# First feed-forward product started between the last attention groups of the front

## The edit

- TensorE: the tail of the front is reordered. The scores of group 7 go ahead of the attend of group 2. The part of the first product that contracts pair 0 goes between the transposes of group 4 and the attend of group 3; pairs 1 to 3 follow behind the last attend, each behind its own wait. Of the identity matmuls in the tail six are left.
- The two heads' outputs of an attend now stand in the same 64 columns of PSUM, one head in the lower 64 partitions and one in the upper, so that ScalarE copies them in one instruction. Groups 4 and 5 get banks 5 and 2.
- For groups 4 to 7 ScalarE writes the rounded high part of x straight out of PSUM, and VectorE makes the low part from PSUM and that high part.
- GpSimd normalises groups 5, 6 and 7 ahead of the splits of groups 2 and 3. VectorE puts the pieces of w_in between the last sums. ScalarE runs the exps of groups 6 and 7 back to back, ahead of the copy for group 3.
- Two loads of pieces of w_in are issued earlier.

```diff
--- before.py
+++ after.py
@@ -235,7 +235,7 @@
         wout_loaded = sems("wout_loaded", 4)
         wout_high, wout_split = sem("wout_high"), sem("wout_split")
         x_high, x_split = sem("x_high"), sem("x_split")
-        first_x_high, first_x_split = sem("first_x_high"), sem("first_x_split")
+        first_x_split = sem("first_x_split")
         h_ready, tanh_ready, g_ready, g_high, g_split, used = (sem(n) for n in (
             "h_ready", "tanh_ready", "g_ready", "g_high", "g_split", "used"))
         acc_done, acc_copied = sem("acc_done"), sem("acc_copied")
@@ -282,7 +282,8 @@
             return grouped((6, 3)[g % 2] if g < FIRST else 6)
 
         def psO(g):
-            return grouped((7, 4)[g % 2] if g < FIRST else 6)
+            bank = (7, 4, 7, 4, 5, 2, 7, 4)[g] if g < FIRST else 6
+            return banks[:, bank, 0:GT].rearrange("p (g c) -> p g c", g=GB)
 
         psH = [banks[:, i, 0:TB] for i in (0, 1)]
         acc = [banks[:, 2 + i, :] for i in range(ST)]
@@ -466,13 +467,13 @@
             for u in range(PAIRS):
                 load_v(sp, u, first_v_loaded[u])
             load_win(0)
+            load_win(1)
             load_qk_unit(PAIRS)
             load_wout(0)
-            load_win(1)
             load_qk_unit(PAIRS + 1)
+            load_win(2)
             load_v_unit(PAIRS)
             load_wout(1)
-            load_win(2)
             load_v_unit(PAIRS + 1)
             load_wout(2)
             load_win(3)
@@ -634,10 +635,12 @@
                                             in_=pair[st][:], in_offset=None).then_inc(scattered, 16)
 
             constants(0)
-            for j in range(3, FIRST + 3):
-                normalise(j - 3)
-                if 6 <= j < 6 + FIRST // 2:
-                    split_x(j - 6)
+            for g in range(FIRST):
+                normalise(g)
+                if g in (3, 4):
+                    split_x(g - 3)
+            split_x(2)
+            split_x(3)
 
             def pieces(s):
                 if (g := begun(s, LAG_SCORE + 2)) is not None:
@@ -734,11 +737,8 @@
                 act.wait_ge(attended, g + 1)
 
                 wait(act, h_ready, FC * (n - 1))
-                for h in range(2):
-                    rows = slice(h * D, (h + 1) * D)
-                    last = act.copy(xraw[rows, n % 2, kk, a, :].rearrange("p (g c) -> p g c", g=GB),
-                                    psO(g)[rows, :, h * WINDOW:(h + 1) * WINDOW])
-                last.then_inc(x_copied, 1)
+                act.copy((xraw if g < FIRST // 2 or g >= FIRST else xh)[:, n % 2, kk, a, :].rearrange("p (g c) -> p g c", g=GB),
+                         psO(g)).then_inc(x_copied, 1)
 
             def high_w_out(c):
                 act.wait_ge(wout_loaded[c // 4], 16)
@@ -748,13 +748,20 @@
             load_k(act, 0, (1, GB, 2 * GB), first_qk_loaded[0])
             for u in range(1, PAIRS):
                 load_k(act, u, parts(u)[0], first_qk_loaded[u])
-            for j in range(FIRST + 5):
-                if 1 <= j < FIRST + 1:
-                    exp(j - 1)
-                if 4 <= j < FIRST + 4:
-                    copy_pT(j - 4)
-                if 5 <= j:
-                    copy_x(j - 5)
+            for g in range(FIRST - 2):
+                exp(g)
+                if g >= 3:
+                    copy_pT(g - 3)
+                if g >= 4:
+                    copy_x(g - 4)
+            exp(FIRST - 2)
+            exp(FIRST - 1)
+            copy_pT(3)
+            for g in range(4, FIRST):
+                copy_pT(g)
+                copy_x(g - 2)
+            copy_x(FIRST - 2)
+            copy_x(FIRST - 1)
 
             def pieces(s):
                 if (g := begun(s, LAG_SCORE + 1)) is not None:
@@ -986,7 +993,17 @@
                 dve.wait_ge(sum_padded, g + 1)
                 dve.reciprocal(rr[:, g % 4, :], rse[:, g % 4, :]).then_inc(inverted, 1)
 
-            for j in range(FIRST + 3):
+            def first_w_in_high(c):
+                cols = slice(c * P, (c + 1) * P)
+                dve.wait_ge(win_loaded[0], 16)
+                dve.tensor_copy(win_h[:, :, cols], win_raw[:, :, cols]).then_inc(first_win_high, 1)
+
+            def first_w_in_low(c):
+                cols = slice(c * P, (c + 1) * P)
+                dve.wait_ge(first_win_high, c + 1)
+                dve.tensor_tensor(win_l[:, :, cols], win_raw[:, :, cols], win_h[:, :, cols], ALU.subtract).then_inc(first_win_split, 1)
+
+            for j in range(FIRST + 1):
                 if j < FIRST:
                     evacuate(j)
                 if j == 1:
@@ -1003,28 +1020,21 @@
                     invert(j - 3)
                 if masks:
                     mask_max(j - 1, [1, 2])
-
-
-
-            def first_w_in(c):
-                cols = slice(c * P, (c + 1) * P)
-                dve.wait_ge(win_loaded[0], 16)
-                dve.tensor_copy(win_h[:, :, cols], win_raw[:, :, cols]).then_inc(first_win_high, 1)
-                dve.wait_ge(first_win_high, c + 1)
-                dve.tensor_tensor(win_l[:, :, cols], win_raw[:, :, cols], win_h[:, :, cols], ALU.subtract).then_inc(first_win_split, 1)
-
-            def first_x(g):
-                high, raw, low = (x[:, 0, pair_of(g), g % 2, :] for x in (xh, xraw, xl))
+            first_w_in_high(0)
+            pad_sum(FIRST - 2)
+            invert(FIRST - 2)
+
+
+
+            first_w_in_low(0)
+            pad_sum(FIRST - 1)
+            invert(FIRST - 1)
+            first_w_in_high(1)
+            first_w_in_low(1)
+            for g in range(FIRST // 2, FIRST):
                 dve.wait_ge(x_copied, g + 1)
-                dve.tensor_copy(high, raw).then_inc(first_x_high, 1)
-                dve.wait_ge(first_x_high, g - FIRST // 2 + 1)
-                dve.tensor_tensor(low, raw, high, ALU.subtract).then_inc(first_x_split, 1)
-
-            first_w_in(0)
-            first_x(FIRST // 2)
-            first_w_in(1)
-            for g in range(FIRST // 2 + 1, FIRST):
-                first_x(g)
+                high, low = (x[:, 0, pair_of(g), g % 2, :].rearrange("p (g c) -> p g c", g=GB) for x in (xh, xl))
+                dve.tensor_tensor(low, psO(g), high, ALU.subtract).then_inc(first_x_split, 1)
 
             def pieces(s):
                 if (g := begun(s, 0)) is not None:
@@ -1389,7 +1399,7 @@
                 for v in range(GB):
                     for h in range(2):
                         own = slice(h * D, (h + 1) * D)
-                        last = pe.matmul(psO(g)[own, v, own], vw[buffer_of(u)][:, GB * a + v, h, :], pT[g % 2][:, v, own],
+                        last = pe.matmul(psO(g)[own, v, :], vw[buffer_of(u)][:, GB * a + v, h, :], pT[g % 2][:, v, own],
                                          start=True, stop=True)
                 last.then_inc(attended, 1)
 
@@ -1400,21 +1410,46 @@
                 for _ in range(times):
                     pe.matmul(banks[:, 0, 0:P], ident[:], ident[:], start=True, stop=True)
 
+            def products(to, stationary, moving, start, stop):
+
+                (sh, sl), (mh, ml) = stationary, moving
+                pe.matmul(to, sh, mh, start=start, stop=False)
+                pe.matmul(to, sh, ml, start=False, stop=False)
+                return pe.matmul(to, sl, mh, start=False, stop=stop)
+
+            def first_product_of(n, c, pairs):
+
+                cols = slice(c * P, (c + 1) * P)
+                for kk in pairs:
+                    if n == 0 and c == 0:
+                        if kk < 2:
+                            pe.wait_ge(x_split, 2 * kk + 2)
+                        else:
+                            pe.wait_ge(first_x_split, 2 * kk - 2)
+                    last = products(psH[c % 2], (win_h[:, kk, cols], win_l[:, kk, cols]),
+                                    [x[:, n % 2, kk, :, :].rearrange("p w t -> p (w t)") for x in (xh, xl)], kk == 0, kk == KC - 1)
+                return last
+
             keep_busy(8)
-            for j in range(FIRST + 5):
-                if j < FIRST:
-                    transpose_qk(j)
-                if 1 <= j < FIRST + 1:
+            for j in range(FIRST):
+                transpose_qk(j)
+                if j >= 1:
                     score(j - 1)
-                if 4 <= j < FIRST + 4:
-                    if j >= FIRST:
-                        keep_busy(3)
+                if j >= 4:
                     transpose_p(j - 4)
-                if 5 <= j:
-                    if j >= FIRST:
-                        keep_busy(2)
+                if 5 <= j < FIRST - 1:
                     attend(j - 5)
-            keep_busy(8)
+            score(FIRST - 1)
+            attend(2)
+            transpose_p(4)
+            keep_busy(6)
+            pe.wait_ge(first_win_split, 1)
+            first_product_of(0, 0, [0])
+            attend(3)
+            for g in range(4, 7):
+                transpose_p(g + 1)
+                attend(g)
+            attend(FIRST - 1)
 
             def pieces(s):
```

(22 more changed lines are left out.)

## The computation

```python
# windowed attention, 64 positions back, heads of 64: (4, 8, 576, 64)
scores = scale * q @ k.T; scores = where((rel >= 0) & (rel < 64), scores, -1e9)
attn = exp(scores - max); attn = attn / (sum(attn) + 1e-9); attn_out = attn @ v
x = attn_out as (2304, 512)
# first feed forward: 512 -> 2048 -> 512
h = x @ w_in; g = h - tanh(h); x2 = g @ w_out
# top-1 of 8 experts by cosine with expert_emb, 512 -> 1024 -> 512 each
out[mask_e] = gate * (relu(x2[mask_e] @ w1[e]) @ w2[e])
```

## Baseline

| | before |
|---|---|
| time, median of 3 | 824.57 us (824.47 to 825.94) |
| the profiled execution's own time | 825.29 us |
| its span in the trace | 823.2 us |
| TensorE matmul busy | 790.8 us (96%) |
| VectorE busy | 475.9 us (58%) |
| ScalarE busy | 367.8 us (45%) |
| GpSimd busy | 202.4 us (25%) |
| mean granted TensorE clock, share of full speed | 0.989 |

### Its profile

How to read it: one execution, slowest core, us unless ns; L and a number is a source line. 1 busy time by engine, 2 the same in 40 slices (tenths; PEclk the granted TensorE clock), 3 DMA queues, 4 the chain that set the end, 5 groups by cost and what they waited for, 6 DMA issues and landing times. The chain is left out here.

```text
span 823.2 us, 16125 instructions
## 1 busy us (share of the span) xinstructions
PE 790.8 (96%) x4585; PEld 683.5 (83%) x4586; DVE 475.9 (58%) x1419; ACT 367.8 (45%) x906; POOL 202.4 (25%) x275
## 2 busy tenths in 40 slices
PE   7999999999999999999999999879999999999992
PEld 6888888888888888888888988768888888888871
DVE  6777555775577567756763576934652614325622
ACT  4555554434443444445433224434663625335523
POOL 4557531223122312231221012311111111111111
PEclk9999999999999999999999999999999999999996
DMA  9872322342224233323210710154563316144410
GB/s 184 240 242 49 59 46 61 97 93 63 66 72 87 37 95 91 75 65 90 70 41 1 267 67 0 39 200 140 198 247 134 140 51 238 44 175 171 170 46 19
DMA packets 132292, 87.85 MB, mean 107 GB/s; under 512 B 104994, under 2 KB 106146, under 8 KB 132226
## 3 DMA queue, kind: packets, MB, share of 16 engines
q1 hardware_dynamic: 124386, 74.92, 31.8%
q0 software_dynamic: 4608, 11.32, 4.4%
q10 hardware_dynamic: 3232, 0.79, 0.5%
HBM read 148.68 MB, written 11.46 MB: 195 GB/s over the span
## 5 line engine op out<-in xcount | busy, mean ns | idle before, releaser
L1432 PE MATMUL banks<-xh,win_h 128*128 128x384 f32 x384 | 136.2, 355 | 2.1 <-DVE gf L1058 1.6
L1434 PE MATMUL banks<-xh,win_l 128*128 128x384 f32 x384 | 128.8, 336 | 0.0
L1433 PE MATMUL banks<-xl,win_h 128*128 128x384 f32 x384 | 128.8, 335 | 0.0
L1062 DVE TENSOR_TENSOR gl<-gf,gh 128x384 fp32r<-128x384 f32 x96 | 56.3, 587 | 106.9 <-ACT gh L779 106.9
L1434 PE MATMUL banks<-wout_h,gl 128*128 128x512 f32 x288 | 114.1, 396 | 0.0
L1433 PE MATMUL banks<-wout_l,gh 128*128 128x512 f32 x288 | 113.7, 395 | 0.0
L1432 PE MATMUL banks<-wout_h,gh 128*128 128x512 f32 x288 | 112.7, 391 | 0.0
L581 POOL TENSOR_TENSOR sm<-sm,rr 128x384 f32<-128x384 f32 x48 | 48.4, 1008 | 260.2 <-DVE rr L987 260.2
L779 ACT CAST gh<-gf 128x384 fp32r<-128x384 f32 x96 | 49.2, 512 | 140.1 <-PE banks L1434 86.6
L772 ACT ACTIVATE gf<-banks 128x384 f32<-128x384 f32 x96 | 47.2, 491 | 131.1 <-PE banks L1434 130.5
L1303 DVE TENSOR_TENSOR hTl<-banks,hTh 128x512 fp32r<-128x512 f32 x48 | 31.1, 686 | 93.9 <-ACT hTh L902 93.7
(11 more groups left out here) (226 smaller groups left out, 1483.1 us busy)
## 6 DMA issues: line engine op xcount, KB each, us to landing
w1raw<-in_moe_w_dram SPq DMA_DIRECT2D x100, 512.0 KB
w2raw<-in_moe_w_dram SPq DMA_DIRECT2D x100, 512.0 KB
x2T<-unit_embeddings SPq DMA_DIRECT2D x20, 256.0 KB, 3.5
junk<-unit_embeddings SPq DMA_DIRECT2D x20, 256.0 KB, 3.3
x_rows<-x SPq DMA_DIRECT2D x6, 768.0 KB, 5.1
wout_raw<-in_moe_w_out_dram SPq DMA_DIRECT2D x4, 1024.0 KB, 6.8
qk<-in_q_dram SPq DMA_DIRECT2D x68, 48.0 KB, 2.2
qk<-in_k_dram SPq DMA_DIRECT2D x64, 48.0 KB, 2.9
```

The lines of the kernel that those rows point to most:

```text
L1062: dve.tensor_tensor(gl[c % 2][:], gf[c % 2][:], gh[c % 2][:], ALU.subtract).then_inc(g_split, 1)
L1432: pe.matmul(to, sh, mh, start=start, stop=False)
L1433: pe.matmul(to, sh, ml, start=False, stop=False)
L1434: return pe.matmul(to, sl, mh, start=False, stop=stop)
```

## A guess before measuring

The prediction took a serial chain in the front's tail, from last exp to first product, as the bound. Gains of 2 to 3, little, 1 to 1.5 and about 1 us made 4 to 6.5, taken as 5: 819.8 us, range 817.8 to 822.8.

## On the chip

The edit saved 0.58% of the run time.

| | before | after |
|---|---|---|
| time, median of 8 runs each | 826.33 us (824.47 to 827.64) | 821.07 us (819.59 to 822.82) |
| ratio of after to before | | 0.9942, 95% interval 0.993 to 0.9953 |
| the profiled execution's own time / its span | 825.29 / 823.2 us | 820.96 / 818.9 us |
| end of the first product of chunk 0 in block 0 | 37.18 us | 32.05 us |
| start of the first product of chunk 2 | 42.05 us | 37.34 us |

The kernel is 0.58% faster, about 4.8 us by the ratio (3.9 to 5.8 by its interval; the two medians differ by 5.26 us). The front's tail gives 5.13 us (37.18 less 32.05) in the two traces, and nearly all of it reaches the end. "Chunk" is a chunk of 128 columns of w_in, each with a product of its own. The last row is the first work of the experts, far behind the tail.

What follows compares the result with a forecast made beforehand.

Steps and rivals of the forecast that it cites:

- The sum, joint by joint: Front's tail: four gains along the chain to the first product, together 4 to 6.5 us, taken as 5 for mis-timed joints.
- the last normalise 2 to 3 us earlier: Group 7's normalise on GpSimd, no longer behind a split of x, starts at 25 to 26 us instead of 27.98.
- about nothing on the way from it to the last copy of x: Transpose, copy, attend, copy after the last normalise keep their length of about 4.5 us or lose a little.
- That the tail is a chain and its gain reaches the end: All work after the first product hangs on its start and keeps TensorE busy, so the gain should reach the end.
- A chain, not TensorE's work: Front's tail, about 21 to 37 us: bound by the chain from last exp to first product, not by TensorE's work.
- Behind the last copy one subtraction instead of 2.4 us: Between last copy of x and first product, one subtraction of 0.4 to 0.6 us remains, gaining 1 to 1.5 us.
- The product's part done early, about 1 us: Of the first product's 2.35 us, pair 0 is done early and pairs 1 and 2 partly fill the wait.
- The rival, the clock falling when fillers go: TensorE idles, the clock halves as products begin, 5 us of matmuls take 10, ending near 826 us; chance of slower 0.05.

## Afterwards

### Why the prediction was right, and where its account was not

The forecast was 819.8 us, 4.8 us below the 824.57 known then; measured were 821.07 against 826.33 us, a ratio of 0.9942 (0.993 to 0.9953).

**The main cause.** In the kernel before, the first feed-forward product (column chunk 0 of block 0) was kept away by two engines side by side, each hiding the other, with a serial tail behind them. TensorE multiplied identities ("fillers") until 34.36 us (one step of the tail took 2.14 us, of which the useful transposes and matmuls need 0.98), and VectorE split x from SBUF until 34.73 us, slowed by GpSimd. The change shortens both at once, and with a new order of the normalises the chain that feeds them, and that product ends 5.13 us earlier, at 32.05 instead of 37.18 us. That each of the three parts is needed is shown by undoing it alone in the changed kernel. With the fillers back the product ends 3.70 us later, with x split from SBUF again 3.55 us (0.64 of it through a lower clock), with GpSimd's old order 1.29 us. In the kernel's time the ratios put these three at 3.0, 3.2 and 2.5 us, each uncertain by over 1 us. They add up to more than the whole gain, as costs of parallel limits do.

From the other side neither the fillers alone nor fillers and splits together bring the whole gain. With the fillers taken out of the kernel before, except for the 8 behind the last attend, the product ended at 37.46 us and the time stayed (ratio 0.9994, 0.998 to 1.0007). With all those fillers and the splits from SBUF gone, but the old order kept, the product started 2.63 us earlier and ended 1.33 us earlier, at a ratio of 0.9974 (0.9964 to 0.9983). The splits alone were not taken out of the kernel before; with the fillers up to 34.36 us and the start of the product at 34.83, they could have given 0.47 us at most. The earlier scores and exps of group 7, the place of the pieces of w_in on VectorE and the two earlier loads were not undone one by one, so their shares stay open.

**The sum, joint by joint: right.** The forecast added four terms: the last normalise 2 to 3 us earlier, about nothing on the way from it to the last copy of x, 1 to 1.5 us behind that copy, and about 1 us of the product itself; 4 to 6.5 us, taken as 5. The two traces give 1.91 us (26.07 instead of 27.98), 0.20 us (4.25 instead of 4.45 from the start of the normalise to that of the copy), 1.35 us (1.05 instead of 2.40 from the copy to the last part of the product that waits for it) and 1.67 us (0.68 instead of 2.35 us of product behind that). That is 5.13 us. The normalise gave a little less than forecast and the product more, and the two made up for each other; that much of the close hit is luck.

**That the tail is a chain and its gain reaches the end: right.** The forecast held that all later work hangs on this start. The gain was 5.13 us at chunk 0, 4.71 at chunk 2, 4.7 at the expert embeddings (80.9 to 76.2 us), 4.3 in the span of the two traces, 4.8 by the ratio. Of the loss on the way 0.42 us is a longer wait for the masks of group 8; the rest is less than executions of one kernel differ by.

**"A chain, not TensorE's work": this was half of it.** Before, TensorE was busy for all of 22 to 33 us, and much of that was fillers. Its queue took up the last transposes 0.98 us after their normalise had ended (28.82 to 29.80) and the last attend 1.00 us after its input had been copied (30.81 to 31.81). The forecast counted the fillers only as a little of the way from the last normalise to the last copy. In the two traces that way is indeed nearly the same. But with the fillers put back into the changed kernel the normalise starts at 26.07 all the same, and the way to the copy is 7.95 us instead of 4.25. The last transposes then ran 4.4 us behind the end of their normalise (26.99 to 31.40), so beside fillers an earlier normalise buys nothing. The profile showed it: in that tail TensorE was idle for almost nothing, and its steps were 2.14 us apart. The normalise, in turn, weighs less than its term. With only GpSimd's order undone it started 2.61 us later and the product ended 1.29 us later, because in the changed kernel TensorE took the last normalise up only 1.30 us after its end.

**Behind the last copy one subtraction instead of 2.4 us: right.** It takes 0.36 us. The reason given, slow splits on VectorE, was the real one: with the splits from SBUF put back, one took 1.41 us and TensorE waited 1.80 us for the last.

**The product's part done early, about 1 us: right in size, wrong in where it comes from.** The forecast had one of the product's four pairs of heads placed between the attends and two more fill the wait. TensorE reached the early pair with six fillers done and still waited 0.76 us for the low part of w_in, with the attend of group 3 held back behind it. With the product as a whole behind the last attend, it ended 0.54 us earlier than in the changed kernel and chunk 2 started 0.96 us earlier (ratio 0.9927, 0.991 to 0.9944). What the term stands for is that the product's first pairs run beside the last copy and subtraction; for that none of them has to stand between the attends.

**The rival, the clock falling when fillers go: not in the changed kernel, but real.** Its granted clock stayed at 1.00 with TensorE busy 6.85 of 8 us in 22 to 30 us. Where fillers were taken out without closing the gaps, it fell: busy 2.42 of 4 us, then 0.61 and 0.50; and with the splits shortened as well, the product took 3.65 us instead of 2.35, at a granted clock of 0.78 and 0.65. The evidence that the forecast used against it (9.94 of 14 us busy at clock 1.00 at the start) was too weak to rule it out. The Trainium skill, "TensorE: Matmul & The Clock Gate", section "What's actually happening", says that a hardware monitor sets the clock by how busy TensorE has been lately; these traces agree, with 0.50 behind the idle stretches.

### What to carry to other kernels

Where an engine's queue holds filler work, read the distance between its useful steps, not its busy share: fillers can become the limit as soon as the data comes faster, taking them out pays only together with whatever else ends at the same time, and where it leaves gaps the granted clock can fall, as it did here in two of the runs. Before a reordering is costed as a chain, list for the awaited instruction every engine that releases it and when; if two end within 0.4 us, as here, removing one gives at most that. Work put early into an in-order queue is only free if its own inputs are there first: its wait is handed on to everything behind it.

### What the runs showed of the hardware

- A VectorE subtraction of 128x192 with both inputs in SBUF took 0.36 us with GpSimd idle and 1.41 to 1.42 us when GpSimd had just started a subtraction of its own; it then ended about 0.2 us after GpSimd's. The same subtraction with one input in PSUM took 0.36 us while GpSimd worked. The Trainium skill, "SBUF — State Buffer", section "Who interferes with whom", states such a rule: a VectorE instruction with two SBUF inputs contends with a GpSimd instruction that reads SBUF, and the one that comes second waits. The traces agree, with these numbers.
- A small operation was hit too: an SBUF to SBUF copy of 128x64 took 0.20 us with GpSimd idle and 1.29 us when it started 0.04 us behind a GpSimd subtraction of 128x512, and TensorE waited 1.06 us in front of the work that it leads to.
- The granted clock was 1.00 in 22 to 30 us of the changed kernel, with TensorE busy 6.85 of 8 us. In the kernel before without its fillers it was 1.00 in 22 to 26 us, with TensorE busy 2.42 of 4 us, and then 0.61 and 0.50; 16 rows of identity matmuls took 2.05 us at 1.00 and 3.10 us there. The matmuls of 128x384 of the product started 0.17 us apart at 1.00 and 0.32 us apart at 0.50.
